# A fused attention and mixing kernel: batches of attention worked in mirrored pairs, another start, and token products between the last turns

### Which function is being tuned?

```python
# attention, B=2, H=8, S=768, D=64, n_global=8, n_local=96
scores = scale * np.matmul(q, k.transpose(0, 1, 3, 2))
keep = is_global | is_local
bias = -slopes[:, None, None] * dist[None, :, :]
scores = np.where(keep, scores + bias[None], -1000000000.0)
a = np.exp(scores - np.max(scores, axis=-1, keepdims=True))
a = a / (np.sum(a, axis=-1, keepdims=True) + 1e-09)
x = np.matmul(a, v)                       # heads side by side: [2, 768, 512]
# token and channel mixing
xt = x.transpose(0, 2, 1)
h = np.maximum(xt @ w_tok1, 0.0) @ w_tok2
u = x + h.transpose(0, 2, 1)
x = u + np.maximum(u @ w_ch1, 0.0) @ w_ch2
# a gated unit: relu, layer norm, spatial product, gate, output product
h = np.maximum(x @ w_in, 0.0)
...
return (gated @ w_out).astype(np.float32)
```

### What was edited?

TensorE's loop now takes two batches per turn of the loop, in an order in which equal work of the two stands together: scores(i+3), turned probabilities(i+1), turn back of a whole pair, values(i), values(i+1), turned probabilities(i+2), scores(i+4). The output of a pair fills one PSUM bank, is copied once and turned back once (four transposes). The first nine token products stand around the last turns. The first keys and queries come in three transfers each (before in two), keys by SyncE's queue and queries by ScalarE's. TensorE transposes the identity eleven times before the first scores; the distance table is built in another order and partly on GpSimd and ScalarE; the second tile of the first batch writes its scores to other banks and the first tile signals by itself.

```diff
-        oT = ar("oT", [P, 2, 2, P], F32)
+        oT = ar("oT", [P, 4, P], F32)
...
-            sp.dma_start(qT[:, 0, 0:2 * P], qp[0, 0, :, 0:2 * P]).then_inc(qk_first, 16)
-            sp.dma_start(qT[:, 0, 2 * P:S], qp[0, 0, :, 2 * P:S]).then_inc(qk_landed[0], 16)
+            sp.dma_start(kk[:, 0, 0:3 * P], kp[0, 0, :, 0:3 * P]).then_inc(qk_first, 16)
+            sp.dma_start(kk[:, 0, 3 * P:7 * P], kp[0, 0, :, 3 * P:7 * P]).then_inc(qk_second, 16)
+            sp.dma_start(kk[:, 0, 7 * P:KB_PAIR * P], kp[0, 0, :, 7 * P:KB_PAIR * P]).then_inc(qk_landed[0], 16)
...
-            act.dma_start(kk[:, 0, 0:3 * P], kp[0, 0, :, 0:3 * P]).then_inc(qk_first, 16)
-            act.dma_start(kk[:, 0, 3 * P:KB_PAIR * P], kp[0, 0, :, 3 * P:KB_PAIR * P]).then_inc(qk_landed[0], 16)
+            act.dma_start(qT[:, 0, 0:2 * P], qp[0, 0, :, 0:2 * P]).then_inc(qk_first, 16)
+            act.dma_start(qT[:, 0, 2 * P:4 * P], qp[0, 0, :, 2 * P:4 * P]).then_inc(qk_second, 16)
+            act.dma_start(qT[:, 0, 4 * P:S], qp[0, 0, :, 4 * P:S]).then_inc(qk_landed[0], 16)
...
             with act.If(fast):
-                copy_probs(0)
-                for i in range(BATCHES):
-                    if i >= 1:
-                        copy_out(i - 1)
-                    if i + 2 < BATCHES:
-                        exps(i + 2, 0)
-                    if i + 1 < BATCHES:
-                        copy_probs(i + 1)
-                    if i + 2 < BATCHES:
-                        exps(i + 2, 1)
-                copy_out(BATCHES - 1)
+                for w in range(TWINS):
+                    if 2 * w + 2 < BATCHES:
+                        exps(2 * w + 2, 0)
+                    copy_probs(2 * w + 1)
+                    if 2 * w + 2 < BATCHES:
+                        exps(2 * w + 2, 1)
+                        exps(2 * w + 3, 0)
+                        exps(2 * w + 3, 1)
+                        copy_probs(2 * w + 2)
+                    copy_out(w)
...
             with dve.If(fast):
+                dve.wait_ge(table_chain, 4)
                 copy_probs(0)
-                for i in range(BATCHES):
-                    if i + 2 < BATCHES:
-                        scores(i + 2)
-                    if i + 1 < BATCHES:
-                        copy_probs(i + 1)
-                    if i % PB == 1:
-                        invert(i // PB)
-                    if i >= 1:
-                        write_x(i - 1)
-                write_x(BATCHES - 1)
+                for w in range(TWINS + 1):
+                    if 2 * w + 2 < BATCHES:
+                        scores(2 * w + 2)
+                    if w < TWINS:
+                        copy_probs(2 * w + 1)
+                    if 2 * w + 2 < BATCHES:
+                        scores(2 * w + 3)
+                    for i in (2 * w - 2, 2 * w - 1) if w > 0 else ():
+                        if i % PB == 0:
+                            invert(i // PB)
+                        write_x(i)
+                    if 2 * w + 2 < BATCHES:
+                        copy_probs(2 * w + 2)
...
+            def tokens_of_first():
+
+                wait_pieces(pe, 0, TOK_END)
+                pe.wait_ge(x_lo, BATCHES // B)
+
+            pe.wait_ge(ident_ready, 1)
+            for k in range(11):
+                tr(ps[:, PT, 0:P], ident[:, :])
             scores(0)
             scores(1)
-            pe.wait_ge(ident_ready, 1)
+            transpose_probs(0)
+            scores(2)
             pe.wait_ge(flag_ready, 1)
             fast = pe.value_load(flag[0:1, 0:1], min_val=0, max_val=1)
             with pe.If(fast):
-                transpose_probs(0)
-                for i in range(BATCHES):
+                values(0)
+                transpose_probs(1)
+                scores(3)
+                values(1)
+                transpose_probs(2)
+                scores(4)
+                for w in range(1, TWINS):
+                    i = 2 * w
+                    if w < TWINS - 1:
+                        scores(i + 3)
+                    else:
+                        tokens_of_first()
+                        pe.wait_ge(scores_read, 4 * (BATCHES - 1))
+                        for k in range(2):
+                            token(k)
+                    transpose_probs(i + 1)
+                    turn_back(w - 1)
+                    if w == TWINS - 1:
+                        for k in range(2, 4):
+                            token(k)
+                    values(i)
+                    values(i + 1)
                     if i + 2 < BATCHES:
-                        scores(i + 2)
-                    if i + 1 < BATCHES:
-                        transpose_probs(i + 1)
-                    if i >= 1:
-                        turn_back(i - 1)
-                    values(i)
-                turn_back(BATCHES - 1)
+                        transpose_probs(i + 2)
+                    if i + 4 < BATCHES:
+                        scores(i + 4)
+                for k in range(4, 9):
+                    token(k)
+                turn_back(TWINS - 1)
+                for k in range(9, 3 * NT * TB):
+                    token(k)
...
```

More of the change, by code:

```diff
@@ L38, in build @@
     BATCHES = PAIRS * PB
+    TWINS = BATCHES // 2
     KB_PAIR = 2 * NT - 1
@@ L180, in build @@
         ident_ready = sem("ident_ready")
-        dist_ready = sem("dist_ready")
+        rel_ready = sem("rel_ready")
+        slope_ready = sem("slope_ready")
+        far_ready = sem("far_ready")
+        glob_ready = sem("glob_ready")
+        table_chain = sem("table_chain")
+        first_row = sem("first_row")
+        qk_second = sem("qk_second")
+        scores_first = sem("scores_first")
         bias_ready = sem("bias_ready")
@@ L393, in place, with score_bank, slope @@
             return n, n % 2, j, n // HP, n % HP
+        def score_bank(i, u, h):
+            return (OT, XT)[h] if i == 0 and u == 1 else SC + 2 * (i % 2) + h
+        def slope(h):
+            return -(2.0 ** (-8.0 * (h + 1) / H)) / SCALE
         def tile_keys(t):
@@ L496, in _ @@
                                pattern=[[-1, P]], channel_multiplier=1).then_inc(ident_ready, 1)
+            pool.wait_ge(rel_ready, 1)
+            pool.wait_ge(far_ready, 1)
+            pool.tensor_tensor(dist[:, 2 * P:3 * P], rel[:, P:2 * P], far[:, P:2 * P], ALU.add).then_inc(table_chain, 1)
+            pool.wait_ge(glob_ready, 1)
+            pool.wait_ge(table_chain, 1)
+            pool.tensor_copy(dist[:, 2 * P:2 * P + GK], glob_dist[:, 0:GK]).then_inc(table_chain, 1)
+            pool.tensor_tensor(dist[:, P:2 * P], rel[:, 0:P], far[:, 0:P], ALU.add).then_inc(table_chain, 1)
+            pool.wait_ge(table_chain, 3)
+            pool.tensor_copy(dist[:, GK:P], dist[:, P + GK:2 * P]).then_inc(table_chain, 1)
             pool.wait_ge(n_ready, 1)
@@ L508, in _ @@
             pool.tensor_copy(flag[:, :], tests[:, 3:4]).then_inc(flag_ready, 1)
-            pool.wait_ge(dist_ready, 1)
+            pool.wait_ge(table_chain, 4)
+            pool.wait_ge(first_row, 1)
             for h in range(2, H):
-                pool.tensor_scalar(bias[:, h, :], dist[:, :], -(2.0 ** (-8.0 * (h + 1) / H)) / SCALE, None, ALU.mult)\
-                    .then_inc(bias_ready, 1)
+                pool.tensor_scalar(bias[:, h, :], dist[:, :], slope(h), None, ALU.mult).then_inc(bias_ready, 1)
             def split_batch(G):
@@ L540, in _ @@
                 pool.wait_ge(probs_ready, 8)
+                pool.wait_ge(pt_copied_act, 1)
+                pool.wait_ge(scores_ready, 3)
                 for buf in range(2):
@@ L589, in _ @@
         def _(act):
-            act.dma_start(kk[:, 0, 0:3 * P], kp[0, 0, :, 0:3 * P]).then_inc(qk_first, 16)
-            act.dma_start(kk[:, 0, 3 * P:KB_PAIR * P], kp[0, 0, :, 3 * P:KB_PAIR * P]).then_inc(qk_landed[0], 16)
-            act.wait_ge(dist_ready, 1)
+            act.dma_start(qT[:, 0, 0:2 * P], qp[0, 0, :, 0:2 * P]).then_inc(qk_first, 16)
+            act.dma_start(qT[:, 0, 2 * P:4 * P], qp[0, 0, :, 2 * P:4 * P]).then_inc(qk_second, 16)
+            act.dma_start(qT[:, 0, 4 * P:S], qp[0, 0, :, 4 * P:S]).then_inc(qk_landed[0], 16)
+            act.wait_ge(rel_ready, 1)
             for h in range(2):
-                act.activation(bias[:, h, P:3 * P], dist[:, P:3 * P], ACT.Copy, scale=-(2.0 ** (-8.0 * (h + 1) / H)) / SCALE)\
+                act.activation(bias[:, h, P:2 * P], rel[:, 0:P], ACT.Copy, scale=slope(h)).then_inc(slope_ready, 1)
+            act.wait_ge(table_chain, 2)
+            for h in range(2):
+                act.activation(bias[:, h, 2 * P:3 * P], dist[:, 2 * P:3 * P], ACT.Copy, scale=slope(h))\
                    .then_inc(bias_first, 1)
@@ L616, in copy_probs, with copy_out @@
                    .then_inc(pt_copied_act, 1)
[L618 to L625, removed]
+            def copy_out(w):
+                act.wait_ge(o_ready, 2 * w + 2)
+                wait(act, xt_ready, w)
```

(105 more changed lines are left out.)

### What does the profiler show before the change?

How to read it: one execution, slowest core, us unless ns; L and a number is a source line. 1 busy time by engine, 2 the same in 40 slices (tenths; PEclk the granted TensorE clock), 3 DMA queues, 4 the chain that set the end, 5 groups by cost and what they waited for, 6 DMA issues and landing times.

```text
span 472.6 us, 6893 instructions
## 1 busy us (share of the span) xinstructions
PE 460.9 (98%) x2616; PEld 393.8 (83%) x2616; DVE 185.1 (39%) x493; ACT 158.1 (33%) x417; POOL 119.3 (25%) x137
## 2 busy tenths in 40 slices
PE   4999999999999999999999999999999999999997
PEld 3777777789988888888888888888999898899985
DVE  6777877226421111511113411335893054214230
ACT  5878888237311110311111211233522114322112
POOL 7898333214142222400001200002680002300000
PEclk9999999999999999999999999999999999999999
DMA  8956464015211211000000000204000100100012
GB/s 315 386 201 215 162 203 150 24 45 179 89 68 45 64 47 44 1 0 1 0 1 0 0 1 0 68 0 122 3 0 1 67 1 0 64 4 1 0 46 89
DMA packets 13905, 32.04 MB, mean 68 GB/s; under 512 B 1584, under 2 KB 3376, under 8 KB 13872
## 3 DMA queue, kind: packets, MB, share of 16 engines
q1 hardware_dynamic: 13584, 30.88, 19.2%
q10 hardware_dynamic: 288, 0.72, 0.4%
HBM read 28.44 MB, written 3.15 MB: 67 GB/s over the span
## 4 chain that ended last, share of the span: by engine, by line
PE 94%; DMA 3%; ACT 1%; issue 0%; DVE 0%; SPq 0%; ACTq 0%; DVEq 0%
PE ps L388 27%; PE ps L386 27%; PE ps L387 27%; PE ps L1076 5%; PE ps L1091 4%; PE ps L1119 4%; DMA kk<-in_k_pairs 2%; PE ps L1179 1%; ACT prob L606 1%; DMA qT<-in_q_pairs 1%; ACT oT L621 0%; ACT probT L614 0%; DVE prob L831 0%; ACT out_sb L738 0%; SPq L436 0%
## 5 line engine op out<-in xcount | busy, mean ns | idle before, releaser
L987 DVE SCALAR_TENSOR_TENSOR R_l<-ps,R_h 128x512 fp32r<-128x512 f32 x36 | 24.9, 692 | 131.9 <-ACT R_h L683 131.9
L683 ACT ACTIVATE R_h<-ps 128x512 fp32r<-128x512 f32 x36 | 21.4, 595 | 131.6 <-PE ps L388 131.6
L565 POOL TENSOR_TENSOR UT_l<-xsum,UT_h 128x512 fp32r<-128x512 f32 x12 | 16.9, 1420 | 132.4 <-ACT UT_h L674 132.4
L606 ACT ACTIVATE prob<-prob,neg_max 128x256 f32<-128x256 f32 (+1 forms) x96 | 46.0, 480 | 12.4 <-DVE neg_max L831 12.3
L831 DVE CUSTOM_DVE_ANT_0 prob<-ps,bias 128x256 f32<-128x256 f32 (+1 forms) x96 | 32.9, 399 | 16.9 <-PE ps L1091 16.9
L386 PE MATMUL ps<-R_h,wc2a 128*128 128x512 f32 x96 | 37.3, 389 | 0.0
L387 PE MATMUL ps<-R_l,wc2a 128*128 128x512 f32 x96 | 37.3, 389 | 0.0
L388 PE MATMUL ps<-R_h,wc2a 128*128 128x512 f32 x96 | 37.3, 389 | 0.0
L1091 PE MATMUL ps<-kk,qT 64*128 64x256 f32 (+1 forms) x192 | 26.9, 403 | 6.7 <-DMA qT<-in_q_pairs 5.2
L388 PE MATMUL ps<-wsp_h,Vn_l 128*128 128x384 f32 x96 | 32.1, 334 | 0.0
L386 PE MATMUL ps<-wsp_h,Vn_h 128*128 128x384 f32 x96 | 32.1, 334 | 0.0
(11 more groups left out here) (149 smaller groups left out, 1116.6 us busy)
## 6 DMA issues: line engine op xcount, KB each, us to landing
vv<-in_v_pairs SPq DMA_DIRECT2D x8, 704.0 KB, 4.1
kk<-in_k_pairs SPq DMA_DIRECT2D x7, 704.0 KB, 7.3
staged<-in_moe_w_ch SPq DMA_DIRECT2D x19, 256.0 KB, 2.8
out<-out_sb SPq DMA_DIRECT2D x12, 256.0 KB, 2.0
qT<-in_q_pairs SPq DMA_DIRECT2D x7, 384.0 KB, 5.7
staged<-in_moe_w_spatial SPq DMA_DIRECT2D x9, 256.0 KB, 2.7
staged<-in_moe_w_in SPq DMA_DIRECT2D x8, 256.0 KB, 2.5
staged<-in_moe_w_tok SPq DMA_DIRECT2D x6, 256.0 KB, 9.5
```

What stands on the lines that cost most here:

```text
L565: pool.tensor_tensor(u, xsum[:, i % 2, :], UT[0][:, d, bass.ds(c * CH, CH)].bitcast(F32), ALU.subtract).then_inc(x2_lo, 1)
L606: act.activation(p, p, ACT.Exp, bias=neg_max[:, i % 2, u, h:h + 1], scale=-1.0, accum_out=den[:, n % 2, j, u, h:h + 1]).then_inc(probs_rea ...
L683: act.activation(R[0][:, f % 3, :], ps[:, 4 + f % 4, :], ACT.Relu).then_inc(ring_hi, 1)
L987: dve.scalar_tensor_tensor(out=R[1][:, f % 3, :], in0=ps[:, 4 + f % 4, :], scalar=0.0, in1=R[0][:, f % 3, :].bitcast(F32), op0=ALU.max, op ...
```

### How long did it take before?

| what | before |
|---|---|
| time, median of 3 runs | 474.43 us (474.09 to 476.54) |
| the profiled execution's own time | 474.41 us |
| its span | 472.6 us |
| TensorE busy over the span | 460.9 us (98%) |
| TensorE busy between 40 and 80 us | 40.0 us |
| ScalarE busy between 40 and 60 us | 17.19 of 20 us |
| VectorE busy between 40 and 60 us | 15.26 of 20 us |
| first score matmul | at 5.23 us, after the first queries landed |
| the sixteen matmul instructions of the first two batches' scores | 3.36 us |
| scores of the third batch (8 instructions) | at 9.71 us, 1.13 us |
| first exponential of ScalarE | at 7.38 us |
| attention's last turn | at 85.76 us |
| first token product | at 86.11 us |
| bytes moved by the DMA queues in 0 to 26 us | 9.26 MB |

### What was expected?

TensorE, busy without a gap from 40 to 80 us, was taken to bound the kernel. 474.4 - 3.8 (pairing) - 1.5 (end) + 0.3 (one more transfer, later turn) gave about 469.4 us, between 467.0 and 472.3.

### Faster or slower?

New time over old: 0.9945, so faster.

| what | before | after |
|---|---|---|
| median | 475.14 us (6 runs, 474.09 to 476.54) | 472.13 us (6 runs, 471.63 to 473.70) |
| ratio of times | 1 | 0.9945, 95% interval 0.9926 to 0.9963 |
| the profiled execution's own time | 474.41 us | 473.70 us |
| its span | 472.6 us | 471.9 us |
| its mean granted TensorE clock | 1.000 | 0.992 |

The change makes the kernel faster by 0.55%, about 3 us, where 5 us were forecast; 472.13 us lies just inside the range given, but the gain is little more than half of the forecast one. Three of the six executions of the kernel before took 474.09 to 474.43 us and three 475.85 to 476.54; against the 474.38 us that it took in the median of 13 later ones, the gain is 2.3 us. The profiled execution is the slowest of the six after the change, so its trace shows only 0.7 us; the five others have a mean clock of 0.992 to 0.996 and take 471.63 to 472.78 us.

What follows compares the result with a forecast made beforehand.

Steps and rivals of the forecast that it cites:

- pairing saves TensorE's own time: TensorE's steady part: a pair has four beginnings of kinds of work instead of six, about 0.38 us less.
- 3.8 us for pairing: TensorE's steady part: about 0.38 us less a pair, in some ten pairs 3.8 us.
- the waits at the end are filled: End: token products fill two waits for the output's copy, 1.0 us; last turned probabilities wait and crawl less, about 0.5 us.
- the wait of the seventh batch for keys grows from 1.5 to over 3 us: Seventh batch's scores: the 1.5 us wait for keys grows to over 3 us, losing the start's and earlier pairing's savings.
- lands at 24.21 us whatever TensorE does: Seventh batch's keys: their transfer takes 9.62 us behind the first weights and lands at 24.21 us regardless of TensorE.
- 0.3 us for one more transfer and for the turn put off: One more transfer issued ahead and one pair not yet turned back cost some 0.3 us.
- a longer wait was priced as time standing still and nothing more: Seventh batch's wait for keys: growing to over 3 us, it loses the start's saving and what pairing saves before it.
- ScalarE keeps up: Steady part: ScalarE is busy 17.19 of 20 us; one copy in place of two relieves it, so it should keep up.
- The forecast's way to the other side: ScalarE falls behind: about 0.7 us wait in each of eleven pairs gives back 7.7 us, about 477 us; slower 0.04.
- 1 to 2 us saved by the start: Start: warm scores and an earlier first exponential save 1 to 2 us, expected lost at the seventh batch's wait.

Runs made afterwards that it cites:

- the last comparison: Kernel before, unedited, as shared reference for its copy with the third pair's keys issued ahead and for the values pulled apart: median 474.54 us (19 runs).

### Why was the prediction right in its direction and too high in its gain?

The forecast was 469.4 us, 5 us less than the 474.4 us of before; the measured gain is 3 us (472.13 against 475.14 us), or 2.3 us against 474.4. **The main cause of the gain is that TensorE begins a new kind of work less often: 5.88 us a pair of batches in place of 6.23, 3.4 us in all up to the last pair. The main reason why only part of the 5 us arrived is one wait, early in the attention: the keys that it waits for came 1.45 us later than before, and the wait took TensorE's clock, 1.25 us more.** The counts below set traces of kernels that kept their clock side by side; runs of the kernel before that kept it take about 474.3 us.

- **Right: pairing saves TensorE's own time.** The prediction read from the rows that each kind of work pays 0.15 to 0.2 us when it begins, and that a pair of batches has four beginnings in place of six, 0.38 us less. Measured: 5.88 us a pair in place of 6.23, so 0.35 us. With the two batches' values pulled apart again, and the wait for keys filled with idle transposes in both kernels, a pair took 6.19 us and the kernel 472.76 in place of 470.88 us. Why a beginning costs is not shown by these runs. The Trainium skill, "TensorEngine Tiling (Array Packing)", Key Properties, says that changing the tiling mode drains TensorE; scores, values and transposes here use 64 x 128, 128 x 64 and 128 x 128 of the array, and the trace agrees as far as it goes: 0.15 us at each change of kind, none between turned probabilities and turned output.
- **A little too high: 3.8 us for pairing.** Nine pairs, not ten, stand behind the wait. From the seventh batch's scores to the last pair's turned probabilities or first token product the kernel before took 56.15 us (24.26 to 80.41) and the change, with the wait filled and so at full clock, 52.74 (25.71 to 78.45): 3.4 us.
- **Right: the waits at the end are filled.** The two waits of 0.5 us for the copied output are gone. From the last pair to the tenth token product the kernel before took 7.86 us and the change 6.34: 1.5 us, as forecast. Both stretches together are 64.01 us (24.26 to 88.27) and 59.08 (25.71 to 84.79), 4.93 us less.
- **Right by luck: the wait of the seventh batch for keys grows from 1.5 to over 3 us.** It grew from 1.48 to 3.48 us, but not for the reason given, a start that is 1 to 2 us shorter and keys that land at the same time. TensorE came to the wait only 0.56 us sooner (22.22 in place of 22.78 us), which two pairs at 0.35 us each would account for; 1.45 us of the growth are keys that landed later.
- **Wrong, the step that failed first: "lands at 24.21 us whatever TensorE does", with 0.3 us for one more transfer and for the turn put off.** The keys landed at 25.66 us, 1.45 us later. The three transfers each of keys and queries at the start moved 2.64 MB in the first 10 us where two each had moved 3.02; the third pair's keys were then issued 1.00 us later and took 0.45 us longer. Nor did the landing of before stand apart from TensorE: SyncE's issue for that buffer had waited 0.7 us for a score matmul; after the change it waited for no engine and was later by its own queue. With two transfers each put back, they landed at 24.41 us. That kernel's time, 471.78 us, can't be told from the change's: TensorE came to the wait 1 us sooner in it and stood still for 3.23 us.
- **Wrong by omission, the second: a longer wait was priced as time standing still and nothing more.** No term of the sum held the clock. In the profiled execution the granted clock fell to half about 2 us into the wait and came back 5.5 us after TensorE went on: sixteen score instructions took 3.36 us where they take 1.79 at full clock. With 30 idle transposes laid into that wait the clock stayed at 1.00 and the kernel took 470.88 us, 1.25 us less, with the keys no sooner. This is the rule of the Trainium skill, "TensorE: Matmul & The Clock Gate", HAM oscillation: a wait for a DMA between bursts of matmuls takes the clock to half. The trace of the change agrees, and the mean clock of all six of its runs (0.992 to 0.996) fits.
- **The sum with what was measured:** 474.3 - 4.93 + 1.45 = 470.8 us, which the kernel with the wait filled confirms (470.88). The last step, + 1.25 for the clock to the change's 472.13, is the difference of the two medians itself and no second proof; the two profiled executions differ by 2.64 us.
- **The wait is where the gain went, not the new order.** With the third pair's keys issued ahead of 1.28 MB of weights that nobody needs so soon, the changed kernel took 468.16 us, ratio 0.9870 (0.9853 to 0.9886). The kernel before with the same edit took 472.82 us.
- **Right: ScalarE keeps up.** The forecast's way to the other side was ScalarE falling behind in the pairs. Its busy time rose from 17.19 to 17.50 us in 40 to 60 us, in which more pairs pass, and TensorE did not wait for it once between 40 and 80 us.
- **Wrong: 1 to 2 us saved by the start.** The first exponential did come 1.54 us sooner (5.84 in place of 7.38 us), but TensorE reached the third batch's scores later, at 10.25 in place of 9.71 us. The scores were not faster: their first eight instructions took 1.68 us before and 1.66 us in the change; without the eleven transposes of the identity they took 1.65, and the kernel 472.56 us.

### What carries over to other kernels?

A faster engine arrives sooner at the same transfer: before adding up a gain, find the next wait for a load behind the change, and move that load ahead of others that are needed later; here that brought the changed kernel 4 us more. A landing time read from a trace does not hold when the loads ahead of it are split in another way: here it moved by 1.45 us. Price a wait of TensorE that grows from 1.5 to 3.5 us twice, as time standing still and as the slow clock after it, and try a few idle matmuls in it to see the second price by itself. Where TensorE alternates between kinds of matmul, put equal work side by side: 0.15 us for each beginning avoided, and no engine held TensorE up in the steady part for it here.

### What did the runs show of the hardware that was not expected?

- The kernel before loses its clock at times too: in the last comparison 5 of its 19 runs had a mean clock of 0.996 and took 475.83 to 476.48 us, the other fourteen 473.92 to 475.03. With its wait of 1.48 us for keys removed by the load order, all ten runs kept it. So this one wait is the likely source of that scatter; no trace of a run that lost its clock is there to show it.
- Eleven transposes (2.61 us, up to 4.3 us) ahead of the first scores did not make these faster: eight score instructions took 1.66 us, and eight with the same mix take 0.93 us later on. The eleven themselves took 0.24 us each, the thirty in the filled wait 0.11. TensorE then stood still for 0.84 us, and the next eight took 2.08 us against 1.13. The granted clock reads 1.00 in these first microseconds, so there the durations tell what the clock column does not. In the trace of the changed kernel with the third pair's keys issued sooner, the second batch's keys happened to be there in time: TensorE went on without a gap, and from 8.13 us on the third batch's scores took 1.14 us, where in the three other kernels with three transfers each they began at 9.93 to 10.25 us, after a gap of 0.52 to 0.84, and took 1.36 to 1.79.
- Three transfers of keys and three of queries for the first pair of heads, in place of two and two and on each other's queues, cost 0.4 MB of the first 10 us of traffic (2.64 against 3.05 MB, with 1369 against 1165 packets).
